# Products of w_hi into an unused PSUM bank in TensorE's waits ahead of the token loop

**Trace summary.** One profiled execution on the slowest core, in us unless ns is written; L12 is line 12 of the kernel. 1 busy time (PEld: TensorE's weight loads), 2 busy tenths in 40 slices (PEclk: granted clock), 3 DMA queues, 4 the chain that ended last, 5 costly groups with the idle time before them and its releaser, 6 DMA issues. The chain is left out here.

```text
span 2084.5 us, 33029 instructions
## 1 busy us (share of the span) xinstructions
PE 1983.6 (95%) x8964; PEld 1466.1 (70%) x8964; DVE 1826.2 (88%) x2511; ACT 1825.9 (88%) x2671; POOL 1872.7 (90%) x1218
## 2 busy tenths in 40 slices
PE   7999799999969999999999999999999999999997
PEld 5777699999946666666666666666666666666664
DVE  5888688888859999999999989999899999999997
ACT  5888566666659999999999999999999999999998
POOL 4777588888839999999999999999999999999997
PEclk9999899999979999999999999999999999999999
DMA  7999876676540111111111111111111111111100
GB/s 202 307 309 310 229 176 174 176 182 169 140 108 21 44 33 32 32 32 33 32 32 32 37 33 33 33 32 48 35 43 32 32 33 32 32 32 32 33 13 13
DMA packets 66556, 176.34 MB, mean 85 GB/s; under 512 B 5191, under 2 KB 8975, under 8 KB 63519
## 3 DMA queue, kind: packets, MB, share of 16 engines
q1 hardware_dynamic: 66407, 174.67, 30.7%
HBM read 102.89 MB, written 71.76 MB: 84 GB/s over the span
## 5 line engine op out<-in xcount | busy, mean ns | idle before, releaser
L657 POOL TENSOR_TENSOR den<-slope,mag 128x832 f32<-128x832 f32 x480 | 947.0, 1973 | 0.0
L910 PE MATMUL acc_p<-g_s,w_out_k 128*128 128x416 f32 x1920 | 768.1, 522 | 48.8 <-DVE oT L830 22.9
L789 DVE SCALAR_TENSOR_TENSOR num<-square,level,h_p 128x832 f32<-128x832 f32 x480 | 517.6, 1078 | 82.3 <-ACT square L695 43.3
L649 POOL TENSOR_SCALAR slope<-mag,den_c 128x832 f32<-128x832 f32 x480 | 499.1, 1040 | 72.3 <-DVE mag L784 49.4
L910 PEld LDWEIGHTS acc_p<-g_s,w_out_k 128*128 128x128 f32 x1920 | 340.5, 189 | 296.0 <-issue 183.2
L822 DVE SCALAR_TENSOR_TENSOR g_s<-num,ratio,r_p 128x832 f32<-128x832 f32 x480 | 517.4, 1078 | 20.0 <-ACT r_p L711 4.6
L695 ACT ACTIVATE square<-h_p,centre 128x832 f32<-128x832 f32 x480 | 469.7, 979 | 41.7 <-DVE mag L784 24.2
L899 PE MATMUL h_p<-xy_hi,w_lo 128*128 128x416 f32 x960 | 460.5, 480 | 5.5 <-DVE num L789 2.8
L704 ACT ACTIVATE den<-den 128x832 f32<-128x832 f32 x480 | 442.4, 922 | 4.6 <-issue 2.9
L711 ACT ACTIVATE r_p<-den 128x832 f32<-128x832 f32 x480 | 428.2, 892 | 0.9 <-DVE g_s L822 0.7
L899 PE MATMUL h_p<-xy_lo,w_hi 128*128 128x416 f32 x960 | 338.5, 353 | 0.0
(11 more groups left out here) (79 smaller groups left out, 2792.8 us busy)
## 6 DMA issues: line engine op xcount, KB each, us to landing
bent<-bent_s SPq DMA_DIRECT2D x60, 576.0 KB, 5.8
bin_s<-bent SPq DMA_DIRECT2D x23, 1440.0 KB, 9.7
x_s<-in_x SPq DMA_DIRECT2D x59, 416.0 KB
vin_s<-back SPq DMA_DIRECT2D x29, 768.0 KB, 6.0
back<-back_s SPq DMA_DIRECT2D x23, 960.0 KB, 7.8
v_s<-in_v SPq DMA_DIRECT2D x30, 416.0 KB
out<-o_s SPq DMA_DIRECT2D x60, 208.0 KB
pos_s<-in_pos_emb SPq DMA_DIRECT2D x30, 88.0 KB
```

The costliest lines, as they stand in the source:

```text
L649: nc.gpsimd.tensor_scalar(slope[:, q % DEEP], mag[:, q % DEEP], den_c[:, 1:2], den_c[:, 0:1], ALU.mult, ALU.add).then_inc(slope_done, 1)
L657: nc.gpsimd.tensor_tensor(den[:, q % DEEP], slope[:, q % DEEP], mag[:, q % DEEP], ALU.mult).then_inc(den_done, 1)
L789: nc.vector.scalar_tensor_tensor(out=num[:, q % NUMS], in0=square[:, q % SQUARES], scalar=level[:], in1=h_p[:, q % 2, :, 0:TOK], op0=ALU.a ...
L910: mm = nc.tensor.matmul(acc_p[:, 0:TOK], w_out_k[:, ft], g_s[:, q % DEEP, t], start=(ft == 0), stop=(ft == FT - 1))
```

**Old kernel.**

| what | value |
|---|---|
| time, median of 3 runs | 2089.32 us (2088.35 to 2089.32) |
| profiled execution, its own time | 2086.96 us |
| profiled execution, span | 2084.5 us |
| busy share of the span: PE, DVE, ACT, POOL | 95%, 88%, 88%, 90% |
| mean granted TensorE clock | 0.988 |
| POOL, L657 and L649 together (third stage) | 1446.1 us |
| TensorE idle ahead of the third stage's first product | 8.82 us |

**Reference program.**

```python
def _attn_ref(x, v, pos_emb, w1, w2):                 # batch 2, 12480 positions, 128 channels
    h_filt = (np.maximum(pos_emb @ w1, 0.0) @ w2) * np.exp(-0.01 * pos)[:, None]
    u = x * v
    y = irfft(rfft(u, n=2*S, axis=1) * rfft(h_filt, n=2*S, axis=0), n=2*S, axis=1)[:, :S]
    return x * y

def _moe_ref(x, w_in, w_out, a, b):                   # 24960 tokens, 128 -> 2048 -> 128
    h = x @ w_in
    P = a[0] + a[1]*h + a[2]*h**2 + a[3]*h**3
    Q = 1.0 + abs(b[0])*abs(h) + abs(b[1])*h**2
    return (P / (Q + 1e-6)) @ w_out

reference = _moe_ref(_attn_ref(x, v, ...).reshape(B * S, D), ...)
```

**Change tried.** In the third stage's prologue, TensorE multiplies tiles of w_hi (128x128 by 128x512) into the first bank of `r_p`: 14 products before the first `rows`, 4 after each `rows`, 5 after each `turn_in`, 32 in all. Nothing reads them, and nothing waits for them but what stands behind them in TensorE's own order.

```diff
+                def warm(times):
+                    for _ in range(times):
+                        nc.tensor.matmul(r_p[:, 0], w_hi[:, 0:128], w_hi[:, 0:512], start=True, stop=True)
+
                 pe.wait_ge(split_done, 6)
+                warm(14)
                 rows(0, 0, 0, 0, lambda: None)
+                warm(4)
                 turn_in(0)
+                warm(5)
                 rows(1, 0, 0, 1, lambda: pe.wait_ge(lo_done, 1))
+                warm(4)
                 turn_in(1)
+                warm(5)
                 for q in range(LEAD_H):
                     hidden(0, q)
                 pe.wait_ge(w_scaled, 1)
```

**Effect.** The kernel needs nearly the same time, 0.24% less.

| what | before | after |
|---|---|---|
| time, median of 10 runs each | 2088.42 us (2086.29 to 2089.32) | 2083.12 us (2082.22 to 2085.23) |
| ratio after to before | | 0.9976, 95% interval 0.9968 to 0.9985 |
| profiled execution: time, span | 2086.96, 2084.5 us | 2085.23, 2083.4 us |
| mean granted TensorE clock | 0.988 | 0.992 |

What follows compares the result with a forecast made beforehand. GpSimd's pace (97.67 us busy in 100) bounds the third stage, from the first magnitudes on. Savings of 0.4, 1.8, 0.4 and 1.0 sum to 3.6 us; forecast 2085.9 us, 3.4 less than 2089.32, range 2083.7 to 2088.8.

Steps and rivals of the forecast that it cites:

- The price of the 14 products: Before the first `rows`: clock rises 4.8 us after TensorE begins; `rows` held up 1.8 us, then about 1.9 instead of 3.7.
- The sum of the prologue: Up to the first pair: first transposes 0.4, second `rows` 1.8, second transposes 0.4, six products 1.0; 3.6 us saved.
- The small groups fit the gaps: Between prologue pieces: four extra products (0.85 us) and five (1.05) just fit gaps of about 0.9 and 1.4.
- The pairs right behind bring nothing: Behind the first pair: pairs go at VectorE's and ScalarE's pace, 2.66 us each, and add no gain.
- The way to slower: Prologue clock stays half: 14 products delay 2.4 us, four shorter groups 0.8 each, giving 2094.9 us; chance of slower 0.06.
- the loop keeps that shift to the end: Third stage's loop: the change is worth as much as it moves the first pair forward, 3.6 us by the sum.

**Why the prediction was right in its mechanism and missed the time.**

The main cause of the measured outcome is the clock of TensorE in the stage's prologue; it accounts for 3.6 of the 5.3 us. Before, the clock was at half (0.50) from the idle end of the stage ahead until 608.8 us, behind the first pair. With the change it rose at 592.0 us and stayed up until 609.1, past the first pair. With the same 32 instructions shrunk to 8 columns each, it stayed at half, and the kernel took 2089.51 us where the kernel before took 2089.70.

- **The price of the 14 products** was right. The prediction had the clock rise 4.8 us after TensorE begins and `rows` begin 1.8 us late, paid back by its own shorter time. Measured: 4.8 us, and 4.9 to 5.1 in three more traces; counted from the stage's start, `rows` began 1.9 us late (592.72 - 587.16 = 5.56 us instead of 590.50 - 586.81 = 3.69) and ended at 7.4 us in both.
- **The sum of the prologue** was right: 3.6 us forecast. Measured from the stage's start to GpSimd's first slope: 20.66, 20.75, 20.96 and 20.81 us in four traces without the gain, 17.12, 17.24 and 17.22 us in three with it. The means differ by 3.6 us.
- **The small groups fit the gaps**: right. They delayed nothing, and the transposes started 0.8 us after `rows` ended in both kernels. They did less than their number suggests: with the 14 products alone the clock also stayed up until the first pair, and the prologue gained 2.9 us.
- **The pairs right behind bring nothing**: right. The clock falls again behind the first pair with and without the change, and GpSimd's first ten pairs took 29.8 us in every trace.
- **The way to slower**, the clock staying at half, did not happen in any of the four traces with the large products.
- **The step that failed is "the loop keeps that shift to the end".** It treats the loop's time as a constant. In the first pair of traces the loop took 2.1 us longer with the change, and in the medians the change gained more than the shift: 5.3 us, where the prologue gives 3.6. What the runs showed instead: the loop jumps back twice, and each time TensorE idles 2.5 to 2.8 us. In some runs the clock falls behind such a stretch and in others not, with the same kernel; where it falls, the 26 pairs round the jump take 1.4 us more in the kernel before (83.2 instead of 81.8 us) and 1.6 more in the changed one (83.3 instead of 81.6). The first trace before showed one fall, the second two; those of the changed kernel two and one. With the jumps written out the loop did keep the shift, 1453.32 us without the change and 1453.35 with it. An idle stretch of 2.68 us was followed by a fall in one trace and an equal one of 2.68 us by none in another, so its length alone does not decide. The Trainium skill, "TensorE: Matmul & The Clock Gate", Part 1, "What's actually happening", says that the window over which the activity is judged is free-running and does not restart with a kernel, so the point at which the clock changes depends on where the work falls in it. The traces are in line with that, but no run here tests it.
- **The size**: 5.3 us were measured where 3.4 were forecast. The forecast ratio, 0.9984, lies within the measured interval (0.9968 to 0.9985). The time forecast, 2085.9 us, does not hold: 2083.12 is below the range's lower end, 2083.7, for two reasons. The kernel before, whose three times gave 2089.32, gave 2088.42 over ten; that 0.9 us lies in which runs were drawn, and alone it is more than the 0.6 us by which the range was missed. And the gain is about 1.7 us more than the prologue's.
- **Those 1.7 us are not settled.** Chance is unlikely: a second comparison gave 2084.42 us against 2089.70, 5.3 us again. They would be about one fall of the clock less per run, but the record does not bear that out. In the traces falls are as frequent with the gain as without: two, one and two in the three traces with the jumps and the full-size or 14 products, one, two and two in the three others with the jumps. An estimate from the spans is no help: in no trace did the stage start before 586.7 us, so a changed kernel with two falls (1496.2 us from there) should span 2082.9 us at least, and with one (1494.7 us) 2081.4; nine of its ten timed spans were below the first figure (2080.4 to 2082.4), but five were also below the second. The mean granted clock of every run gives a rough count, as it is recorded to three decimals only: 0.9878 over 39 runs before and 0.9923 over 16 after (an estimate: 18.6 us of half clock less). The prologue explains 17.1 us of these, since its stretch at half clock lasted 23.9 us before and 6.8 after. The other 1.5 us are about half a fall (each lasted over 3 us), so fewer falls would explain a part at most. With the jumps written out the gain came down to 4.3 us by the medians and 3.7 by the traces. That the change makes falls rarer is not shown, and the cause of the 1.7 us stays open.

**What to carry to other kernels.**

Where an engine's clock depends on its recent work, look at the granted clock of each prologue and each loop jump, not at the mean of the run. Dummy products ahead of a needed transfer cost nothing if the faster clock pays their delay back at once, which here it did to 0.1 us; most of the gain came from getting the clock up, and little from filling the gaps behind. Before a gain of a few microseconds is put down to a change, compare at least two traces of each kernel for events that come and go.

**What the runs showed of the hardware that was not expected.**

- An idle stretch of 2.5 to 2.8 us on TensorE was enough for half clock afterwards in all first jumps seen (six traces) and in four of six second jumps. In the kernel before the second one cost it once and once not.
- Writing the loop out, which takes both stretches away, brought 10.0 us (2089.99 to 2079.98 us), twice what this change brings: the jumps cost the stage time even where the clock stays up. The 26 pairs round the second jump took 79.2 us written out, 81.8 with the jump and no fall, and 83.2 with a fall.
- GpSimd's own pace differs between traces of the same kernel: its slope took 1040 and 1045 ns on average in two traces of the kernel before, and its denominator 1973 and 1976 ns. Over 480 pairs that made 1446.1 and 1450.3 us of busy time. Little of it reached the loop's time: away from the jumps, the 180 pairs behind the tenth took 547.8 and 547.9 us.
